# Last stage of a three-stage kernel: order of up and down products, and of VectorE's work, changed

## The diff under test

Eight up products are issued before the first down tile, the first three of them into the banks of the output (0 to 2), product 3 into the spare bank. Down tile 0 then waits until VectorE has taken products 0 to 2 out of those banks. After it three down tiles are done, and from then on each up product n is followed by down tile n-5. The fifth bank in the last chunk is gone, as is the case of product 0 ahead of reciprocal 1 on VectorE. ScalarE's copies of the output columns come with lag 5 instead of 4, and the first two columns of each chunk have a semaphore step of their own.

```diff
--- before.py
+++ after.py
@@ -1177,7 +1177,6 @@
     out_bank = [psum[:, j, :] for j in range(CT)]
     h_bank = [psum[:, j, 0:CHUNK] for j in (3, 4, 6, 7)]
     spare_bank = psum[:, 5, 0:CHUNK]
-    LOOP = 2 * FT2
     DEPTH = 8
     HALF_F = FT2 // 2
 
@@ -1187,14 +1186,13 @@
 
     TURN = [8, 10, 12, 14]
 
-    FINAL = (NCH - 1) * FT2
-    five_banks = h_bank + [spare_bank]
+    AHEAD, LAG = 8, 5
 
     def bank_of(n):
-        if n >= FINAL:
-            return five_banks[(n - FINAL) % 5]
-        return spare_bank if n == 4 else h_bank[n % 4]
-
+
+        if n < CT:
+            return psum[:, n, 0:CHUNK]
+        return spare_bank if n == CT else h_bank[n % 4]
 
     def pipeline(eng, ops, depth):
 
@@ -1275,7 +1273,7 @@
                     pool.indirect_dma_start(io["out"], bass.IndirectOffsetOnAxis(ap=ids[:, w, j:j + 1], axis=0),
                                             osb[:, j], None).then_inc(stored, 16)
 
-        pipeline(pool, [(3, g_low), (0, u), (1, quotient), (5, scatter_out)], DEPTH)
+        pipeline(pool, [(3, g_low), (0, u), (1, quotient), (LAG + 1, scatter_out)], DEPTH)
 
     def tensor(pe):
         ranks, tiles = t["ranks", pe.engine], t["tiles", pe.engine]
@@ -1285,7 +1283,7 @@
             if not (isinstance(c, int) and c == 0):
                 pe.wait_ge(x2_out, c * KT + k)
                 if c == 1 and k == 0:
-                    pe.wait_ge(g_done, 5)
+                    pe.wait_ge(g_done, CT + 1)
             for j in range(CT):
                 last = pe.transpose(x_bank(c, k)[:, j * P:(j + 1) * P], yrow[:, w, j, k * P:(k + 1) * P], ident[:])
             last.then_inc(turned, 1)
@@ -1293,10 +1291,10 @@
         def up(c, n):
             chunk, g = at(c, n)
             f, w = n % FT2, (n // FT2) % 2
-            if n == 4:
+            if n == CT:
                 pe.wait_ge(y_out, tiles)
-            elif n != FINAL + 4:
-                behind(pe, g_done, c, n, 5 if n > FINAL + 4 else 4)
+            elif n >= AHEAD:
+                pe.wait_ge(g_done, n - 3)
             cols = slice(f * P, (f + 1) * P)
             for k in range(KT):
                 if f == 0:
@@ -1307,12 +1305,6 @@
                                  start=False, stop=(k == KT - 1))
             last.then_inc(up_done, 1)
 
-        def ups(c, n):
-            if n <= FINAL + 4:
-                up(c, n)
-            if FINAL + 4 <= n < NCH * FT2 - 1:
-                up(c, n + 1)
-
         def down_col(c, n, j):
             f = n % FT2
             half, fh = divmod(f, HALF_F)
@@ -1330,13 +1322,15 @@
             if n == NCH * FT2 - 2:
                 return
             pe.wait_ge(g_lo_done, g + 1)
+            if n == 0:
+                pe.wait_ge(g_done, CT)
             for j in range(CT):
                 if f == 0 and chunk:
                     pe.wait_ge(out_ready, chunk * CT - (CT - 1 - j))
                 if n == NCH * FT2 - 1:
                     down_col(c, n - 1, j)
                 last = down_col(c, n, j)
-                if n == NCH * FT2 - 1:
+                if f == FT2 - 1 and (j < CT - 1 or chunk == NCH - 1):
                     last.then_inc(col_done, 1)
             if n < NCH * FT2 - 1:
                 last.then_inc(down_done, 1)
@@ -1346,7 +1340,16 @@
         pe.wait_ge(w_in_done, IN_PIECES)
         pe.wait_ge(w1_ready, WP * (ranks + 1))
         pe.wait_ge(x_out, tiles + 1)
-        pipeline(pe, [(0, ups), (4, down), (0, next_chunk(turn))], DEPTH)
+        for n in range(AHEAD):
+            up(0, n)
+        for n in range(AHEAD - LAG):
+            down(0, n)
+        for n in range(AHEAD, NCH * FT2):
+            up(0, n)
+            down(0, n - LAG)
+            next_chunk(turn)(0, n)
+        for n in range(NCH * FT2 - LAG, NCH * FT2):
+            down(0, n)
 
     def scalar(act):
         ranks, tiles = t["ranks", act.engine], t["tiles", act.engine]
@@ -1387,8 +1390,8 @@
                 if chunk:
                     act.wait_ge(stored, chunk * CT * 16)
                 for j in columns:
-                    if chunk == NCH - 1:
-                        act.wait_ge(col_done, j + 1)
+                    if j < CT - 1 or chunk == NCH - 1:
+                        act.wait_ge(col_done, chunk * (CT - 1) + j + 1)
                     else:
                         act.wait_ge(down_done, g + 1)
                     act.copy(osb[:, j], out_bank[j]).then_inc(out_ready, 1)
@@ -1401,7 +1404,7 @@
         act.wait_ge(w1_ready, WP * (ranks + 1))
         act.wait_ge(y_stored, 16 * (tiles + YRING))
         pipeline(act, [(0, exps), (0, first_steps(w_high)), (0, denominator),
-                       (4, out_copy([0])), (2, g_high), (0, next_chunk(x_high)), (4, out_copy([1, 2]))], DEPTH)
+                       (LAG, out_copy([0])), (2, g_high), (0, next_chunk(x_high)), (LAG, out_copy([1, 2]))], DEPTH)
 
     def vector(dve):
         ranks = t["ranks", dve.engine]
@@ -1417,14 +1420,6 @@
             dve.wait_ge(v_done, g + 1)
             dve.reciprocal(rr[:, n % 4], rr[:, n % 4]).then_inc(r_done, 1)
 
-        def first_product(c, n):
-            if n == 0:
-                product(c, n)
-
-        def next_product(c, n):
-            if n > 0:
-                product(c, n)
-
         def product(c, n):
             _, g = at(c, n)
             dve.wait_ge(q_done, g + 1)
@@ -1457,7 +1452,7 @@
         for k in range(KT):
             x_low(0, k, 0)
         read_ids(0, 0)
-        pipeline(dve, [(0, clamp), (2, first_product), (1, invert), (2, next_product), (0, next_ids), (0, next_chunk(x_low)),
+        pipeline(dve, [(0, clamp), (1, invert), (2, product), (0, next_ids), (0, next_chunk(x_low)),
                        (0, first_steps(w_low))], DEPTH)
 
     return {"sync": sync, "gpsimd": gpsimd, "tensor": tensor, "scalar": scalar, "vector": vector}
```

## The computation

```python
def _moe2_ref(x, w_in, w_out):                # x 2304x512, w_in 512x2048, w_out 2048x512
    h = x @ w_in
    sp = np.where(h > 20.0, h, np.log1p(np.exp(np.minimum(h, 20.0))))
    g = h * np.tanh(sp)
    return (g @ w_out).astype(np.float32)
```

## Baseline

| what | value |
|---|---|
| device time, median of three runs | 996.15 us |
| the profiled execution: its own time / its span | 996.23 us / 994.6 us |
| TensorE busy, whole span | 958.8 us (96%) |
| VectorE / ScalarE / GpSimd busy | 676.6 / 504.1 / 485.6 us |
| first matmul of the last stage | 566.97 us |
| TensorE busy in 577 to 582 us; granted clock | 1.08 us; 0.87 |
| TensorE busy in 582 to 588 us; granted clock | 6.00 us; 0.54 |
| TensorE busy in 588 to 594 us; granted clock | 6.00 us; 1.00 |
| TensorE idle before matmuls, 600 to 960 us | 1.7 us in 4 waits |
| TensorE idle before a matmul, 960 to 995 us | 0.9 us in one wait |

### Its profile

The page is one execution under the profiler, slowest core; times in us unless marked ns, Lnnn a source line. Parts: engine busy times, 40 slices in busy tenths (PEclk is TensorE's granted clock), DMA queues, the critical chain, the costliest instruction groups (busy, mean ns, idle before and its releaser), DMA issues.

```text
span 994.6 us, 17781 instructions
## 1 busy us (share of the span) xinstructions
PE 958.8 (96%) x6144; PEld 801.8 (81%) x6145; DVE 676.6 (68%) x1227; ACT 504.1 (51%) x971; POOL 485.6 (49%) x576
## 2 busy tenths in 40 slices
PE   5999999999997999999999989999999999999996
PEld 3777777777776878888887778889889888898995
DVE  5788888898893551111115489978878888788784
ACT  4666666666663242222235455555555545455552
POOL 4222225776332166400000066786787676777885
PEclk9999999999998999999999989999999999999999
DMA  3112117323111447311125300000100100000000
GB/s 113 60 49 95 50 49 282 121 72 109 67 46 55 161 126 274 91 43 43 45 75 188 123 10 1 33 33 1 33 32 1 33 32 1 33 1 1 33 1 32
DMA packets 21786, 65.86 MB, mean 66 GB/s; under 512 B 3536, under 2 KB 3536, under 8 KB 21456
## 3 DMA queue, kind: packets, MB, share of 16 engines
q1 hardware_dynamic: 14368, 39.90, 11.7%
q0 software_dynamic: 4896, 20.00, 5.7%
q10 hardware_dynamic: 2448, 5.01, 1.9%
HBM read 46.63 MB, written 18.27 MB: 65 GB/s over the span
## 4 chain that ended last, share of the span: by engine, by line
PE 55%; POOL 5%; DVE 4%; issue 3%; ACT 1%; DMA 1%; ACTq 0%; DVEq 0%; POOLq 0%; SPq 0%
PE psum L1320 5%; PE psum L1306 5%; PE psum L1304 5%; PE psum L1305 5%; PE psum L1322 5%; PE psum L1321 5%; PE psum L985 3%; PE psum L987 3%; PE psum L986 3%; PE psum L1012 3%; PE psum L1014 3%; PE psum L1013 3%; DVE rr L1418 2%; PE psum L996 2%; POOL g_lo L1265 1%
## 5 line engine op out<-in xcount | busy, mean ns | idle before, releaser
L1418 DVE RECIPROCAL rr<-rr 128x384 f32<-128x384 f32 x96 | 244.1, 2543 | 9.2 <-ACT rr L1366 9.2
L503 ACT ACTIVATE prob<-ssb,smin 128x576 f32<-128x576 f32 x144 | 111.6, 776 | 90.5 <-DVE ssb L608 90.5
L1254 POOL TENSOR_TENSOR uu<-uu,ex 128x384 f32<-128x384 f32 x96 | 97.2, 1013 | 106.6 <-ACT uu L1360 106.1
L608 DVE TENSOR_SCALAR_CACHE_REDUCE ssb<-psum,tauk 128x576 f32<-128x576 f32 x144 | 112.4, 814 | 46.8 <-PE psum L381 46.5
L1304 PE MATMUL psum<-x2T_hi,w_in_hi 128*128 128x384 f32 x384 | 131.0, 341 | 1.7 <-DVE x2T_lo L1436 1.7
L1306 PE MATMUL psum<-x2T_hi,w_in_lo 128*128 128x384 f32 x384 | 129.7, 338 | 0.0
L1305 PE MATMUL psum<-x2T_lo,w_in_hi 128*128 128x384 f32 x384 | 129.1, 336 | 0.0
L299 POOL TENSOR_TENSOR limit<-smin,margin 128x2 f32<-128x2 f32 (+1 forms) x80 | 59.2, 740 | 138.5 <-DVE ssb L608 138.3
L1066 DVE TENSOR_TENSOR hT_lo<-psum,hT_hi 128x512 fp32r<-128x512 f32 x38 | 26.2, 691 | 140.7 <-ACT hT_hi L1043 135.6
L1320 PE MATMUL psum<-w_hi,g_hi 128*128 128x512 f32 x288 | 115.3, 400 | 6.5 <-POOL g_lo L1265 6.5
L1322 PE MATMUL psum<-w_hi,g_lo 128*128 128x512 f32 x288 | 114.5, 398 | 0.0
(11 more groups left out here) (206 smaller groups left out, 2214.2 us busy)
## 6 DMA issues: line engine op xcount, KB each, us to landing
qk<-in_qk_dram SPq DMA_DIRECT2D x16, 640.0 KB, 4.0
vsb<-in_v_dram SPq DMA_DIRECT2D x16, 512.0 KB, 3.5
xrow<-xs ACTq DMA_DIRECT2D x17, 288.0 KB, 2.9
ys<-ysb SPq DMA_DIRECT2D x19, 257.0 KB, 3.2
stage<-in_w_in_dram POOLq DMA_DIRECT2D x16, 256.0 KB, 3.6
wa<-in_wa_dram SPq DMA_DIRECT2D x8, 512.0 KB, 7.2
wb<-in_wb_dram SPq DMA_DIRECT2D x8, 512.0 KB, 10.4
xs<-zrow SPq DMA_DIRECT2D x11, 288.0 KB, 3.0
```

Source lines behind the costliest of these rows:

```text
L503: act.activation(prob[:, n % 3, cols], ssb[:, w, cols], ACT.Exp, bias=smin[:, w, h:h + 1], scale=-1.0).then_inc(exp_done, 1)
L608: dve.tensor_scalar(ssb[:, w, h * S:(h + 1) * S].rearrange("p (a q) -> p a q", a=2), b_bank if h else a_bank, factor, BIG, ALU.mult, ALU.m ...
L1418: dve.reciprocal(rr[:, n % 4], rr[:, n % 4]).then_inc(r_done, 1)
```

## Measured

About level: a run takes 0.35% less time than it did.

The changed kernel takes 992.57 us (median of 7 runs, 991.71 to 993.28) against 996.15 us of the kernel before in the same comparison (7 runs, 995.25 to 996.77): the ratio is 0.9965 with a 95% interval of 0.9953 to 0.9976.

What follows compares the result with a forecast made beforehand. The prediction took TensorE to bound the last stage almost throughout, with VectorE limiting the gain at its start. Its only term was that gain: 996.15 - 0.9 = 995.3 us, range 993.2 to 997.6.

Steps and rivals of the forecast that it cites:

- Only the stage's start can move: Last stage: TensorE is the limit almost throughout, matmul count and final order stay, so only the start can shift.
- The gain at the start, 0.9 us: Start of last stage: 14 ups and nine downs at 624.1 us, reached about 0.9 us later by the old order.
- The steps at the start: Last stage: third output bank free at 585.6 us, TensorE idling about 2 us there and some 2 us for product 4.
- The count behind them: Last stage, after the start's waits: only 14 ups and nine downs at 624.1 us, about 0.9 us ahead of before.
- The sum: Whole kernel: 996.15 - 0.9 = 995.3 us, the start's gain being the only term.
- VectorE sets the pace of ups 9 to 14: Early last stage: VectorE limits, 9.41 us per two steps, about 2.4 us ahead; TensorE waits 0.7 us at ups 9, 11, 13.
- The reordered product on VectorE: Start of last stage: VectorE's third product, freeing the third output bank, ends at 585.6 us instead of 586.06.
- A second fall of the clock as the way to slower: Before up 8: idling drops the clock, costing 2.08 + 2.10 us, about 1.5 absorbed; 998.0 us; slower: 0.13.
- Column signals gain nothing: Last stage: ScalarE reaches the copy only after its denominator, when the down tile is long done; no gain.
- The end does not move: End of last stage: matmul number and order unchanged, as five down tiles already stand behind the last up product.

## Looking back

### Why the prediction was wrong

- **Only the stage's start can move: wrong, and the main cause of the miss.** The prediction took the stage between its start and its end to be fully bound by TensorE and gave it no term. But TensorE waited there four times for a low part from GpSimd, 0.38 to 0.49 us each, 1.7 us in all, and with what each wait costs beyond its idle time that is 2.76 us: by so much the stretch behind up 14 became shorter when the waits went. So 2.76 of the 3.60 us by which the stage became shorter in the traces were gained there. The waits stood in the table of the profile before, and were not priced. The cause is that GpSimd issues the three scatters of a finished chunk in a row, 3.5 to 3.6 us in which no low part is made. With the down tiles four behind, the low part behind the burst ends 0.05 us before its down tile starts: the down tile had waited for it. With five behind it ends 3.6 us before. Three runs on the chip show it. With the scatters issued one per step in the kernel before, and nothing else changed, the waits went, and it took 992.97 us against 995.72. With five behind, but only five ups ahead as before, they went too, and it took 993.55 us against 995.72. With eight ups ahead, but four behind and the last chunk as before, they were back, again 1.7 us in four waits.
- **The gain at the start, 0.9 us: 1.01 us in the traces, in part by luck.** Up 14 starts 54.99 us after the first up instead of 58.10, with one down tile of 2.10 us fewer done: 1.01 us net. The steps at the start are well met: the third output bank came free at 585.2 us (585.6 forecast), and TensorE idled 1.5 and 1.8 us (2 and 2 forecast). The count behind them is not. Fourteen ups and nine downs were forecast done at 624.1 us, about 0.9 us before the old order; they were done at 621.9, and by the old order at 623.0. Both times were about 2.1 us too late, one product, and the difference hides it. And the 58.10 us belong to a profile with a long stretch of low clock. In another profile with the same start (only the scatters spread) that time was 56.94 us, and against it the start gains nothing (0.15 us lost).
- **The sum.** In these traces 1.01 us at the start and 2.76 us at the boundaries, less 0.17 us by which the last chunk became longer, make the 3.60 us by which the stage is shorter. That the medians differ by 3.58 us agrees more closely than one profile of each kernel can bear. The same kernel without column signals is 3.5 us below the kernel before, with its scatters spread 3.0 us. Spreading the scatters of the kernel before gives 2.75 us alone, so that 0.3 to 0.8 us is left for the start, which the intervals do not separate from nothing.
- **VectorE sets the pace of ups 9 to 14: right.** In all five profiled kernels with eight ups ahead, up 14 starts 54.96 to 54.99 us after the first, with four or with five down tiles behind, with and without a fall of the clock. Product 10, which frees the bank of up 14, ended 2.7 us earlier than before (2.4 us forecast).
- **The reordered product on VectorE: mis-sized, and never run alone.** It was to free the third output bank 0.5 us earlier. Product 2 ended 18.29 us after the stage's first up instead of 19.09, 0.8 us earlier, and it did so too in the kernel with five ups ahead as before. So this gain comes from VectorE's order and not from the eight ups. What the order alone is worth in the kernel's time stays open.
- **A second fall of the clock as the way to slower: it happened and cost nothing.** The granted clock was 0.72 in 594 to 600 us in the changed kernel. The prediction let later waits absorb 1.5 of the 4.2 us it charged. Only about 1.6 us were lost (up 8 took 3.32 us to the next tile, the down tile behind it 2.52), because the clock was back within that down tile: its first two matmuls stand 0.43 us from the next, the later ones 0.23 us. All of that was absorbed: in the kernel without column signals the clock stayed at 1.00 there, and up 14 started 54.97 us after the first up. Up matmuls stand 0.32 us apart in the low stretch and 0.17 us before it. The Trainium skill, "TensorE: Matmul & The Clock Gate", Part 1, gives two levels, 1.2 and 2.4 GHz, and the trace agrees.
- **Column signals gain nothing: right.** Without them the changed kernel takes 992.25 us. In the changed kernel ScalarE copies the first column of chunk 0 from 652.91 us, right behind a denominator and 1.3 us after the chunk's last down tile is done.
- **The end does not move: right, but for a reason that was worth naming.** The wait at the very end is 0.9 us in both kernels. Behind the last up product stand six down tiles in both (tiles 90 to 95), not the five of the prediction. The change takes away the fifth bank of the last chunk and pays for it with one more tile of lag. With eight ahead and only four behind, and no fifth bank, the kernel took 997.12 us against 995.72, slightly slower than before (ratio 1.0001 to 1.0019): TensorE waited 0.96 and 1.78 us for the last low parts. With the fifth bank and the old order of the last chunk put back it took 993.50 us against 995.79.

The start without the lag (993.50 us, 0.9976) and the lag without the eight ups (993.55 us, 0.9975) are each worth some 2.2 to 2.3 us, both together 3.0 to 3.6. By the medians alone the two could still add, as their intervals are wide. The traces, one profile each, say that they do not: from the first up to the mark in the last down tiles the stage is 3.14 us shorter with the one, 2.45 us with the other and 3.60 us with both. The sum is 2.0 us more than both together, and the low clock stretch at the start made a difference of 1.2 us. Part of the reason is the common limit: the starts of ups 9 to 14 belong to VectorE either way, so that with five behind one down tile less fits in front of up 14, and its 2.10 us are worked off later. Part may be that both kernels hold VectorE's new order.

How much of the medians is the length of the low clock stretch after the old 3.9 us of idle time is not shown. That it varies fits the runs of the kernel before in the two later comparisons: the 17 with a mean granted clock of 0.991 or less took 996.5 us in the mean, the 25 with 0.992 or more 995.1 us.

### What to carry to other kernels

A stage in which one engine is busy nearly all the time can still hold short waits that recur at every chunk boundary. List them by total and by count, take the distance of starts around one of them as its price, and look at what the engine that ended the wait did just before. Here it was a burst of DMA issues on GpSimd, and an extra tile of lag removes the waits as well as one issue per step does. And count how many limits a start has before adding gains: what one order saves, the next limit may take back.

### What the hardware showed that was not expected

An indirect scatter of a 128x512 tile takes GpSimd itself 0.96 to 1.07 us to issue, as long as a 128x384 tensor operation there (1.02 us), plus about 0.3 us before the next one. Three in a row are 3.5 to 3.6 us without arithmetic. The Trainium skill, "GPSIMD Engine Reference", section 8, calls this engine the only option for indirect DMAs. The program uses no other in any run here, so that the remedy tried is where in the order they stand, not on which engine.

A short wait costs more than the idle time that is listed for it. The waits of 0.38 to 0.49 us moved the start of the down tile by 0.55 to 0.66 us in the kernel before. Most of the difference is the way of counting: idle time starts at the modelled end of the last matmul, which is 0.34 us long, while the next one would have started 0.17 us after it. The rest is real: the first matmul after a wait takes 0.50 instead of 0.39 us, and the down tile 2.20 instead of 2.10 us.

The clock did not fall after the 1.5 us of idle time before the first down tile in any of the five profiles that have it. After the 1.8 us before up 8 it fell in the changed kernel (0.72 in 594 to 600 us) and not in the one without column signals (1.00), nor in the one with spread scatters, at the same waits. What decides it stays open.
